# Eight multiplications of zeros on TensorE before the first keys arrive

### Which function is being tuned?

```python
def _attn_ref(q, k, v):
    block, window = (32, 16)
    k_sum = k.reshape(B, H, nb, block, D).max(axis=3)
    v_sum = v.reshape(B, H, nb, block, D).mean(axis=3)
    scores_l = scale * np.matmul(q, k.transpose(0, 1, 3, 2))
    mask_l = np.abs(pos[:, None] - pos[None, :]) < window
    scores_s = scale * np.einsum('bhsd,bhnd->bhsn', q, k_sum)
    scores_s = scores_s + np.log(block)
    scores_l_m = np.where(mask_l, scores_l, -1000000000.0)
    scores_all = np.concatenate([scores_l_m, scores_s], axis=-1)
    a = softmax(scores_all)
    return np.matmul(a, np.concatenate([v, v_sum], axis=2))

# layer 1: (silu(x @ w_gate) * (x @ w_val)) @ w_out        512 -> 1536 -> 512
# layer 2: P(h) / Q(h) @ w_out2, with h = x @ w_in         512 -> 2048 -> 512
```

### Which lines change?

VectorE clears `pT` at its start, ahead of its other memsets. TensorE waits for that and then multiplies eight times 128 columns of these zeros, as bf16, with 512 columns of them, into PSUM bank 7, and only then waits for the identity matrix and the first keys. Nothing reads the result; bank 7 and `pT` are written anew before their first use in attention.

```diff
+        idle_ready = sem("idle_ready")
...
+            nc.vector.memset(pT[:], 0.0).then_inc(idle_ready, 1)
             for a in range(2):
                 nc.vector.memset(off_diagonal(0, a), 0.0).then_inc(q_zeroed[0], 1)
...
             mm = nc.tensor.matmul
             tr = nc.tensor.transpose
+
+            idle = pT[:].rearrange("p h c -> p (h c)").bitcast(BF16)
+            pe.wait_ge(idle_ready, 1)
+            for _ in range(8):
+                mm(psum[:, 7, :], idle[:, 0:P], idle[:, 0:TOKENS], start=True, stop=True)
             pe.wait_ge(ident_ready, 1)
```

### What does the profiler show before the change?

How to read it: one execution, slowest core, us unless ns; L and a number is a source line. 1 busy time by engine, 2 the same in 40 slices (tenths; PEclk the granted TensorE clock), 3 DMA queues, 4 the chain that set the end, 5 groups by cost and what they waited for, 6 DMA issues and landing times.

```text
span 676.4 us, 9475 instructions
## 1 busy us (share of the span) xinstructions
PE 644.0 (95%) x3288; PEld 526.4 (78%) x3288; DVE 408.2 (60%) x629; ACT 361.1 (53%) x721; POOL 361.0 (53%) x301
## 2 busy tenths in 40 slices
PE   5888989999999999999999997999999999999997
PEld 3576577788888888888888886888888888888885
DVE  5588775422334322224222236988888888888885
ACT  4487465322223222223222237877788777787774
POOL 5334344544444444444444435777767776677763
PEclk9999999999999999999999997999999999999999
DMA  7879576600000000000000060000000000010001
GB/s 192 197 212 252 142 201 221 268 0 0 0 0 1 0 0 0 0 0 0 0 0 0 0 214 4 0 1 2 0 35 28 1 1 0 1 62 1 1 0 62
DMA packets 44912, 35.54 MB, mean 53 GB/s; under 512 B 19792, under 2 KB 38224, under 8 KB 44368
## 3 DMA queue, kind: packets, MB, share of 16 engines
q1 hardware_dynamic: 44880, 35.13, 17.1%
HBM read 31.98 MB, written 3.15 MB: 52 GB/s over the span
## 4 chain that ended last, share of the span: by engine, by line
PE 82%; DVE 8%; ACT 4%; DMA 3%; issue 2%; POOL 1%; SPq 0%; DVEq 0%; POOLq 0%
PE psum L959 16%; PE psum L960 16%; PE psum L961 16%; PE psum L1030 6%; PE psum L1031 6%; PE psum L1032 6%; PE psum L934 5%; PE psum L933 5%; PE psum L932 5%; ACT arena L533 2%; DMA raw<-in_moe_w_out 2%; DVE top L711 2%; PE psum L874 1%; PE psum L879 1%; DVE pT L738 1%
## 5 line engine op out<-in xcount | busy, mean ns | idle before, releaser
L959 PE MATMUL psum<-xh,w_in 128*128 128x512 f32 (+1 forms) x480 | 188.3, 392 | 4.7 <-DVE arena L813 3.8
L961 PE MATMUL psum<-xh,w_in 128*128 128x512 f32 (+1 forms) x480 | 187.7, 391 | 0.0
L960 PE MATMUL psum<-xl,w_in 128*128 128x512 f32 (+1 forms) x480 | 187.7, 391 | 0.0
L429 POOL TENSOR_TENSOR w_o<-raw,w_o 128x512 fp32r<-128x512 f32 x84 | 108.5, 1293 | 118.8 <-ACT w_o L567 85.9
L753 DVE TENSOR_TENSOR arena<-psum,arena 128x512 f32<-128x512 f32 x36 | 24.9, 691 | 189.8 <-PE psum L961 187.6
L429 POOL TENSOR_TENSOR w_in<-raw,w_in 128x1024 fp32r<-128x1024 f32 x36 | 86.4, 2400 | 71.8 <-ACT w_in L525 71.8
L959 PEld LDWEIGHTS psum<-xh,w_in 128*128 128x128 f32 x480 | 90.6, 189 | 24.5 <-POOL w_in L429 5.3
L961 PEld LDWEIGHTS psum<-xh,w_in 128*128 128x128 f32 x480 | 90.7, 189 | 18.9
L960 PEld LDWEIGHTS psum<-xl,w_in 128*128 128x128 f32 x480 | 90.7, 189 | 18.7
L567 ACT CAST w_o<-raw 128x512 fp32r (+1 forms) x36 | 22.3, 623 | 127.1 <-PE psum L934 126.1
L484 POOL TENSOR_TENSOR arena<-arena 128x512 f32<-128x512 f32 x48 | 62.1, 1293 | 49.3 <-ACT arena L625 49.3
(11 more groups left out here) (85 smaller groups left out, 1068.1 us busy)
## 6 DMA issues: line engine op xcount, KB each, us to landing
raw<-in_moe_w_out SPq DMA_DIRECT2D x2, 3072.0 KB, 12.2
arena<-in_v SPq DMA_DIRECT2D x24, 192.0 KB, 4.0
arena<-in_moe_w_in SPq DMA_DIRECT2D x1, 4096.0 KB, 14.5
raw<-in_moe_w_gate SPq DMA_DIRECT2D x4, 768.0 KB, 5.8
raw<-in_moe_w_val SPq DMA_DIRECT2D x4, 768.0 KB, 5.3
out<-raw SPq DMA_DIRECT2D x12, 256.0 KB, 2.2
raw<-in_q SPq DMA_DIRECT2D x5, 512.0 KB, 4.3
raw<-in_v SPq DMA_DIRECT2D x4, 512.0 KB, 4.8
```

The lines of the kernel that those rows point to most:

```text
L429: nc.gpsimd.tensor_tensor(dst[LO], src, dst[HI].bitcast(F32), ALU.subtract).then_inc(lo_done, 1)
L959: mm(bank, wh, xh[:, m, tok], start=(m == 0), stop=False)
L960: mm(bank, wh, xl[:, m, tok], start=False, stop=False)
L961: last = mm(bank, wl, xh[:, m, tok], start=False, stop=(m == KT - 1))
```

### How fast was the old version?

| | us |
|---|---|
| median of three runs | 677.89 |
| lowest, highest | 676.72, 678.95 |
| the profiled execution, its own time | 678.95 |
| its span in the trace | 676.4 |
| TensorE busy | 644.0 (95%) |
| VectorE busy | 408.2 (60%) |
| ScalarE busy | 361.1 (53%) |
| GpSimd busy | 361.0 (53%) |

### What did the forecast say?

The start was taken as bound by a chain of waits through the first keys, slow transposes and ScalarE's copies: 2.16 us given back, less 0.4 us, so 677.89 - 1.8 = 676.1 us, range 674.9 to 678.1.

### What happened to the run time?

About level: a run takes 0.24% less time than it did.

With the change the kernel takes 676.12 us (median of 22 runs, 674.79 to 677.89) against 677.91 us before (22 runs, 675.87 to 680.19). The ratio is 0.9976, with a 95% interval of 0.9966 to 0.9987: 1.8 us faster at the middle, between 0.9 and 2.3 us by the interval. A later comparison on one chip gave 675.84 us (8 runs) against 678.15 us (19 runs), ratio 0.9966 (0.9949 to 0.9984).

A forecast was written before the change was run, and what follows sets the result against it.

The forecast's parts named there:

- The main cause: Start of the kernel: eight multiplications of zeros lift TensorE's clock before the first keys; without that lift, gain 0 to 1 us.
- The low clock: Start: TensorE at its lower level until about 14 us, read from four transposes taking 1.10 us early, 0.60 us later.
- The zeros: Before the first keys: memset done at about 1.85 us, eight multiplications 3.7 us, finished at about 5.5 us, off the chain.
- The term for the key tiles: Transposes of the first three key tiles: each gives back 0.50 us if the clock is up by then.
- The term for the query tile: Eight transposes of the query tile: 1.75 us against 1.09 us later, so 0.66 us given back.
- The discount of 0.4 us: Start of attention: 0.4 us taken off because query and value tiles may land too late for the quicker start.
- I expect no second drop: Behind the first tiles: the clock stays up, since later tiles ran fast with longer gaps between them; no size given.
- the start's lead: Rest of attention moves forward whole, with the w_out transfer (13.34 us on the chain) and all behind it: 1.8 us.

### Why was the prediction right, and which of its steps failed?

I forecast 676.1 us and 676.12 us were measured. The mechanism is right: zeros multiplied on TensorE while it waits for the first keys lift its clock for the transposes of these keys. The sum was 0.50 us for each of three key tiles and 0.66 us for the query tile, less 0.4 us for late transfers, 1.8 us in all. That it met the measured 1.8 us so closely is luck: the runs correct every one of its terms.

**The main cause holds.** The multiplications of zeros bring TensorE's clock from 1.2 to 2.4 GHz by the time that it turns the first key tile, or while it does so. The eight transposes of the first key tile took 1.94 us in all five traces without the eight multiplications, and 1.06, 1.27 and 1.40 us in the three with them. With the memset kept and the multiplications taken out, the gain was gone: ratio 1.0001 (0.9985 to 1.0016) to the kernel before, against 0.9976 (0.9966 to 0.9987) for the whole change. With two in place of eight, the trace showed the low level until the value tiles and the time was 677.14 us against 675.84 us. The Trainium skill, "TensorE: Matmul & The Clock Gate", section "What's actually happening", says that the half rate is the default state and that activity releases it; by this the trace agrees: the first zeros follow each other every 0.43 us, which is 512 columns at 1.2 GHz, and with the clock up eight transposes take 1.06 us where they take 1.94 us at the lower level.

**The low clock was rightly read from durations, not from the record.** I took four transposes on the chain of waits, 1.10 us early and 0.60 us later, for a low clock that the granted clock doesn't show. It reads 1.00 from the start of every trace, also where eight transposes take 1.94 us and not 1.06 to 1.22. In all eight traces it shows a low clock only after the clock has once come up. The same page of the Trainium skill warns, in a caveat of its section "Seeing it yourself", that trace events of the clock have been observed to be unreliable; here it is the stretch before the first rise that reads wrong.

**The zeros fit ahead of the keys only just.** I forecast them done just before the keys and so off the chain of waits; in all three traces with them the chain begins with the memset and the zeros. I put their end at 5.5 us, by doubling the 0.23 us of a 512-column multiplication; by the timeline it was 5.12 us in one trace and 5.40 us in two, with the transposes starting right behind them, at 5.10 and 5.19 us. In the five traces without the eight, the first keys landed at 5.66, 5.31, 5.16, 4.96 and 4.94 us, and the transposes started 0.14 us later, at 5.08 us at the earliest. So in some executions the zeros now hold up the transposes, by 0.1 us at most in these traces.

**The term for the key tiles was mis-sized.** I counted 0.50 us for each of three, 1.50 us. In the second trace of the changed kernel, the starts of consecutive tiles lay 2.38, 2.07 and 2.06 us apart, against 2.51, 2.52 and 2.52 us before: 1.04 us in all. The first tile gave only 0.13 us there, because its transposes began just before the clock rose (1.40 us for eight). From the first transposes to the query tile it took 6.18 and 6.51 us in the two traces of the changed kernel and 6.43 us with more zeros in the gaps, against 7.55 us before: the term is 1.04 to 1.37 us.

**The term for the query tile failed.** I counted 0.66 us. The clock made the tile itself shorter (1.22 us against 1.73 us), but from its start to the first value multiplication it took 2.51 us against 2.49 us: nothing. In all eight traces this stretch took 2.49 to 2.52 us, at either level of the clock. With the clock up, VectorE holds the next step there. It first reduces the last key tile (1.22 us) and copies the queries out behind that, and TensorE waits 1.29 us for it. The chain of waits of that run reads

```profile
11.58 0.64 ACT arena L510
...
12.25 1.22 DVE raw L707
13.47 0.61 DVE arena L693
...
14.21 3.59 PE psum L881 x8
```

where in the first trace of the kernel before it went through TensorE (1.75 us) and ScalarE. A faster engine handed the chain to the next one.

**The discount of 0.4 us had the wrong reason.** I took it off for query and value tiles that land late. In both traces of the changed kernel, what ended each wait of TensorE before the first scores was a copy by ScalarE or VectorE, not such a transfer.

**"I expect no second drop" failed.** In one of two traces of the changed kernel the granted clock fell to 0.50 shortly before 12 us. The value multiplications, which I had left out of the sum as equal on both sides, took 5.84 us in place of 3.59 us, and the first scores came at 19.57 us, 0.20 us later than in the first trace of before. I had argued that later tiles ran fast with longer gaps between them. So they did: from 24 to 34 us of the kernel before, TensorE was busy for 1.02 to 1.72 us of every 2 us at the full clock. But ahead of the fall it was busy for 1.02 to 1.18 us in each of three such slices. Why one execution falls there and the other doesn't is not shown. How often it falls can't be read from the times either. In thirty runs of the changed kernel, the eight with a mean granted clock of 0.992 or less were the slowest five of 22 and the slowest three of 8, 676.67 to 677.89 us, and the profiled one with the fall was among them. The mean doesn't tell where the clock was low, though: 14 of 42 runs of the kernel before had such a mean too, and an execution with the memset alone had 0.995 in spite of a fall at the start that its trace shows. With three more multiplications of zeros in each of the four gaps the clock held, and six runs gave 675.07 us, none of them with such a mean; this is what one would expect if the gaps cause the fall, and too few runs to show it.

**The kernel before is not one start either.** I took the trace at hand as typical: clock up at about 14 us, value multiplications at full rate. A second trace took 5.06 us for the value multiplications, with two multiplications of zeros it was 4.50 us, with the memset alone 4.10 us. This is a likely reason, not a shown one, that the median gains 1.8 us where the key tiles give 1.04 to 1.37 us: in some executions the change may also save a low clock in the value tiles that the first trace of before didn't show. In the two traces of each kernel, the first scores start at 19.75 us on average before the change (19.37, 20.13) and at 18.66 us with it (19.57, 17.74). Over all traces, the first scores start at 19.44 us on average in the five without the first eight (19.37, 20.13, 18.73, 19.92, 19.07) and at 18.33 us in the three with them (19.57, 17.74, 17.67). Both ways they are 1.1 us apart. This lies within the 0.9 to 2.3 us that the interval allows; the rest I can't attribute.

**That the start's lead reaches the end was right where it could be seen.** I had the whole of attention move forward with its start, and the transfer of w_out (weights of layer 1), which starts when attention ends, with it. In seven of eight traces this transfer was issued 84.1 to 84.3 us after the first scores, with first scores from 17.74 to 20.13 us. In the eighth, with more zeros in the gaps, it took 85.6 us, with a weight transfer of 10.05 us on the chain between them. In the second trace of the changed kernel, the 1.63 us at the first scores were 1.67 us at the transfer of w_out; but 0.61 us of them come from keys that landed late in the trace of before, and only 1.02 us lie between the first transposes and the first scores. Behind attention, chance of the same size is added: the stretch from the end of the wait between the layers to the end took 260.0 us in one trace of the changed kernel and 261.4 us in the other, and 261.3 us before, with the same work in it.

Left open: whether two multiplications gain something of their own (0.9986, 0.9973 to 0.9999), and by how much filling the gaps beats the change (675.07 against 675.84 us in six and eight runs).

### What carries over to other kernels?

Where TensorE idles at the start of a kernel and its first work is on the chain of waits, multiplications of zeros that end just as the data arrives can buy the full clock for that work, as they did here. Take the clock there from the durations of equal instructions early and late, not from the granted clock. Price only what stays on TensorE: look at which engine takes over the chain when TensorE gets faster, and whether its gaps behind the start are such that the clock falls again. A gain of 0.3% can't be read from one pair of traces: compare a landmark just behind the change in several, and the medians of many runs.

### What did the runs show of the hardware that was not expected?

- Multiplying zeros counts: the clock came up although every operand was zero, in all three traces that began with eight such multiplications of 512 columns (1.06, 1.27 and 1.40 us for the first eight transposes, against 1.94 us without).
- Transposes alone brought it up too: with the memset and no zeros, TensorE had done nothing but transposes when eight of them went from 1.94 us in the first key tile to 1.70 us in the second and 1.21 us in the third.
- The clock fell during work, not only during idleness: to 0.50 while TensorE was busy for 1.02 to 1.18 us of every 2 us, with no gap longer than 0.98 us ahead of the fall at about 11.5 us. In another execution of the same program, with 1.02 to 1.18 us busy in the slices from 6 to 12 us, it didn't fall. Of eight traces, three show such a fall before the first scores: this one, the one with the memset alone (at about 12.3 us) and one of the kernel before (at about 14.7 us).
- After the wait of 3.8 us between the layers, the clock stayed low for different lengths in the same code: by the slices, until about 420.9 us in the trace of before and until 417.7 us in the first of the changed kernel, and the time behind the wait was 261.3 and 260.0 us. With the memset alone it was still up at the end of the wait (steps of 0.23 us) and fell about 1 us later, while TensorE worked without a gap (steps of 0.43 us from 415.42 us on).
